# A gated linear attention ahead of two expert layers: VectorE's products of two SBUF inputs behind its scans, and the state's decay on GpSimd

## The diff under test

In `pre` both scans of each kind come first, then routing work of the chunk before, then Rq, and Kb as one product in place of two halves (so `k_ready` counts one for each unit, not two). POOL forms rkp of a unit once that unit's Kb is written, two units ahead; it does the decay of the state (`decay`) behind that, and its scatter ahead of the masks. VectorE's scan waits until the decay that reads the same Q buffer is done. In the last chunk the state's sum, its decay and the key transposes, whose result nothing reads, are left out. ScalarE's and TensorE's waits follow.

```diff
--- before.py
+++ after.py
@@ -279,7 +279,7 @@
             sp.dma_start(rtW2[:, :, :], wg2_in).then_inc(small_in, 16)
 
             def reload(u, c, b):
-                sp.wait_ge(k_ready, 2 * u + 2)
+                sp.wait_ge(k_ready, u + 1)
                 sp.wait_ge(w_checked, u + 1)
                 sp.wait_ge(rk_mult, u + 1)
                 load_unit(c, b)
@@ -368,6 +368,7 @@
             def products(u, b):
 
                 gp.wait_ge(rkw_in[b % 2], 64 * (b // 2 + 1) + 32 * (u - b))
+                gp.wait_ge(k_ready, u + 1)
                 if u >= 2:
                     gp.wait_ge(d_done, u - 1)
                 gp.tensor_tensor(rkp[:, b % 2], rk[:, b % 2, 0], rk[:, b % 2, 1], ALU.mult).then_inc(rk_mult, 1)
@@ -395,23 +396,31 @@
                         in_=rows[:, q, b, :], in_offset=None, bounds_check=SLOTS - 1, oob_is_err=False)\
                       .then_inc(landed[q][b], 16)
 
+            def decay(u, b):
+
+                gp.wait_ge(s_added, u + 1)
+                part(gp)
+                gp.tensor_tensor(St[:, b, :, 0:D], St[:, b, :, 0:D], bcast_inner(Q[:, u % LIVE].rearrange("p (a t) -> p a t", t=C1)[:, :, C], D), ALU.mult)\
+                  .then_inc(s_ready, 1)
+
             def first(u, b):
-                products(0, 0)
-                products(1, 1)
+                products(u, b)
                 masks(u, b)
 
             def step(c, u, b, nu, nb):
                 if nu is not None:
-                    masks(nu, nb)
-                if u + 2 < UNITS:
-                    products(u + 2, (b + 2) % B)
+                    products(nu, nb)
+                if c < NCHUNK - 1:
+                    decay(u, b)
                 if b == B - 1 and c > 0:
                     tokens(c - 1, c - 1, (c - 1) % 2)
                     scatter((c - 1) % 2, range(B) if c == NCHUNK - 1 else range(1))
                 elif c > 1:
                     scatter(c % 2, range(b + 1, b + 2))
-
-            each_unit(gp, 1, first, step)
+                if nu is not None:
+                    masks(nu, nb)
+
+            each_unit(gp, 2, first, step)
             tokens(NCHUNK - 1, NCHUNK - 1, (NCHUNK - 1) % 2)
             scatter((NCHUNK - 1) % 2, range(B))
 
@@ -521,7 +530,8 @@
             def step(c, u, b, nu, nb):
                 if nu is not None:
                     copy_a(nu, nb)
-                    copy_kt(nu, nb)
+                    if nu < UNITS - B:
+                        copy_kt(nu, nb)
                 if c > 0 and b == 1:
                     copy_lt(c - 1)
                 if u + 2 < UNITS:
@@ -695,15 +705,12 @@
             link(v.reciprocal(tau[:, 1:2], tau[:, 0:1]))
             v.tensor_tensor(en[:, 8:9], en[:, 7:8], tau[:, 1:2], ALU.mult).then_inc(e_ready, 1)
 
-            def pre(u, b):
-
+            def pre(u, b, route):
 
                 par, k = b % 2, u % LIVE
                 v.wait_ge(rkw_in[par], 64 * (b // 2 + 1) + 32 * (u - b))
-                def weigh(hf):
-                    v.tensor_tensor(Kb[:, k, 2 * hf:2 * hf + 2], rk[:, par, 1, 2 * hf:2 * hf + 2],
-                                    SF[:, hf * HSEG:(hf + 1) * HSEG].rearrange("p (a t) -> p a t", t=C1)[:, :, 0:C], ALU.mult).then_inc(k_ready, 1)
-
+                if u > 2:
+                    v.wait_ge(s_ready, min(u - 2, UNITS - B))
                 for hf in range(2):
                     v.tensor_tensor_scan(Q[:, k, hf * HSEG:(hf + 1) * HSEG], wb[:, par, hf * HSEG:(hf + 1) * HSEG], bank[7][:, 0:HSEG],
                                          1.0, ALU.mult, ALU.add).then_inc(q_ready, 1)
@@ -712,16 +719,14 @@
                 whole = Q[:, k].rearrange("p (a t) -> p a t", t=C1)
                 for hf in range(2):
                     v.reciprocal(bank[7][:, LASTQ + C - 1:LASTQ + HSEG - 1:C1], whole[:, 2 * hf:2 * hf + 2, C]).then_inc(iq_ready, 1)
-                    if hf == 0:
-                        v.tensor_tensor(Rq[:, k], rk[:, par, 0], whole[:, :, 0:C], ALU.mult).then_inc(r_ready, 1)
-                    else:
-                        weigh(0)
                     v.wait_ge(iq_ready, 2 * u + hf + 1)
                     top = (hf + 1) * HSEG - 2
                     v.tensor_tensor_scan(SF[:, top:(None if hf == 0 else HSEG - 1):-1], wb[:, par, top + 2:hf * HSEG + 1:-1],
                                          bank[7][:, LASTQ + HSEG - 2:LASTQ - 1:-1], 1.0, ALU.mult, ALU.add).then_inc(sf_ready, 1)
                     v.wait_ge(sf_ready, 2 * u + hf + 1)
-                weigh(1)
+                route()
+                v.tensor_tensor(Rq[:, k], rk[:, par, 0], whole[:, :, 0:C], ALU.mult).then_inc(r_ready, 1)
+                v.tensor_tensor(Kb[:, k], rk[:, par, 1], SF.rearrange("p (a t) -> p a t", t=C1)[:, :, 0:C], ALU.mult).then_inc(k_ready, 1)
 
             def spread(u, c, b):
                 v.wait_ge(v_loaded[b], 48 * (c + 1))
@@ -730,29 +735,31 @@
 
             def step(c, u, b, nu, nb):
                 par = b % 2
+
+                def route():
+                    if c > 0 and b == 2:
+                        norms1(c - 1, c - 1)
+                        choose1(c - 1)
+                    if c > 0 and b == 3:
+                        place1(c - 1, c - 1, (c - 1) % 2)
+
                 if u == 0:
                     spread(0, 0, 0)
-                if c > 0 and b == 2:
-                    norms1(c - 1, c - 1)
-                    choose1(c - 1)
                 if nu is not None:
-                    pre(nu, nb)
+                    pre(nu, nb, route)
+                else:
+                    route()
                 if u + 1 < UNITS:
                     spread(u + 1, (u + 1) // B, (b + 1) % B)
-                if c > 0 and b == 3:
-                    place1(c - 1, c - 1, (c - 1) % 2)
-
-                v.wait_ge(su_done, u + 1)
-                v.tensor_tensor(St[:, b, :, 0:D], St[:, b, :, 0:D], bank[5][:, 0:PAIRS * D].rearrange("p (a e) -> p a e", a=PAIRS), ALU.add).then_inc(s_added, 1)
-                v.wait_ge(s_added, u + 1)
-                v.tensor_tensor(St[:, b, :, 0:D], St[:, b, :, 0:D], bcast_inner(Q[:, u % LIVE].rearrange("p (a t) -> p a t", t=C1)[:, :, C], D), ALU.mult)\
-                 .then_inc(s_ready, 1)
+
+                if c < NCHUNK - 1:
+                    v.wait_ge(su_done, u + 1)
+                    v.tensor_tensor(St[:, b, :, 0:D], St[:, b, :, 0:D], bank[5][:, 0:PAIRS * D].rearrange("p (a e) -> p a e", a=PAIRS), ALU.add).then_inc(s_added, 1)
 
                 if c > 1 and b == 0:
                     v.wait_ge(rt["lt_ps"], c - 1)
                 v.wait_ge(y_done, u + 1)
                 v.wait_ge(dv_ready, u + 1)
-                v.wait_ge(s_ready, u + 1)
                 v.tensor_tensor(YT[:, c % 2, b], bank[6][:, :].rearrange("p (a t) -> p a t", a=PAIRS), dv[:, par], ALU.add).then_inc(yt_ready, 1)
 
             rt = rts[0]
@@ -851,7 +858,7 @@
 
             v.wait_ge(gp_const, 2)
             link(v.tensor_copy(oh5[:, 0, 0], accbase[:, :]))
-            each_unit(v, 2, pre, step)
+            each_unit(v, 2, lambda u, b: pre(u, b, lambda: None), step)
 
 
             split_lo(0, 0, 0)
@@ -1050,7 +1057,7 @@
             def attend(u):
 
                 k = u % LIVE
-                pe.wait_ge(k_ready, 2 * u + 2)
+                pe.wait_ge(k_ready, u + 1)
                 if u > 0:
                     pe.wait_ge(a_copied, 2 * u)
                 for a in range(PAIRS):
@@ -1082,8 +1089,8 @@
             def back(u, c, b):
 
                 pe.wait_ge(yt_ready, u + 1)
-                pe.wait_ge(kt_copied, min(u + 3, UNITS))
-                if u >= UNITS - 2:
+                pe.wait_ge(kt_copied, min(u + 3, UNITS - B))
+                if u >= UNITS - B - 2:
                     pe.wait_ge(sq_done, u)
                 for a in range(PAIRS):
                     last = pe.transpose(bank[4][:, a * C:(a + 1) * C], YT[:, c % 2, b, a, :], ident[:, :])
@@ -1120,25 +1127,29 @@
                 if nu is not None:
                     attend(nu)
                     diagonal(nu, nb)
-                    keys(nu)
+                    if nu < UNITS - B:
+                        keys(nu)
 
                 if u > 0:
                     pe.wait_ge(yt_ready, u)
+                if c > 0:
+                    pe.wait_ge(s_ready, u - B + 1)
                 for a in range(PAIRS):
                     for q in halves:
                         pe.matmul(bank[6][q, a * C:(a + 1) * C], St[q, b, a, :], Rq[q, k, a, :],
                                   start=(a == 0), stop=False, skip_group_check=True)
 
-                pe.wait_ge(kt_copied, u + 1)
                 pe.wait_ge(v_loaded[b], 48 * (c + 1))
-                if u > 0:
-                    pe.wait_ge(s_added, u)
-                for a in range(PAIRS):
-                    for hf, q in enumerate(halves):
-                        h = 2 * a + hf
-                        last = pe.matmul(bank[5][q, a * D:(a + 1) * D], KT[:, par, a, q],
```

(12 more changed lines are left out.)

## What the kernel has to compute

```python
for t in range(S):
    kt, vt, rt, wt = (k[:, :, t], v[:, :, t], r[:, :, t], w[:, :, t])
    cur = np.einsum('bhd,bhe->bhde', u[None] * kt, vt)
    y[:, :, t] = np.einsum('bhd,bhde->bhe', rt, state + cur)
    state = wt[:, :, :, None] * state + np.einsum('bhd,bhe->bhde', kt, vt)
...
x = np.ascontiguousarray(attn_out.transpose(0, 2, 1, 3)).reshape(B * S, H * D)
x = _moe_ref(x=x, **moe_kwargs)
return _moe2_ref(x=x, **moe2_kwargs)
```

## Baseline

| | before |
|---|---|
| median of 3 runs (lowest to highest) | 867.24 us (866.93 to 870.03) |
| the profiled execution's own time | 866.79 us |
| its span in the profile, mean granted TensorE clock | 865.1 us, 0.952 |
| busy PE, DVE, ACT, POOL | 756.5, 537.1, 394.5, 148.9 us |
| the first YT starts, the last YT starts (24 units) | 40.8 us, 219.5 us |
| chain that ended last, by engine | PE 62%, DVE 23%, issue 5%, ACT 3% |

### One profiled run, no edit

One profiled execution on the slowest core, in us unless ns is written; L12 is line 12 of the kernel. 1 busy time (PEld: TensorE's weight loads), 2 busy tenths in 40 slices (PEclk: granted clock), 3 DMA queues, 4 the chain that ended last, 5 costly groups with the idle time before them and its releaser, 6 DMA issues.

```text
span 865.1 us, 21623 instructions
## 1 busy us (share of the span) xinstructions
PE 756.5 (87%) x5663; PEld 666.0 (77%) x5664; DVE 537.1 (62%) x1409; ACT 394.5 (46%) x764; POOL 148.9 (17%) x177
## 2 busy tenths in 40 slices
PE   0687988989359999999999999839999999999994
PEld 0566776767348898988888888838999999989993
DVE  4999999999647557464657557445454363526621
ACT  1455656557316445363546446305444252525520
POOL 3332534435300000000000000000011001000100
PEclk9999989889769999999999999969999999999998
DMA  3554668643265334233335334133443342514110
GB/s 61 135 139 111 158 150 234 184 132 103 106 218 165 97 113 143 74 107 105 102 109 175 102 104 152 66 103 112 136 153 109 109 155 71 185 37 154 65 40 25
DMA packets 50270, 103.77 MB, mean 120 GB/s; under 512 B 7921, under 2 KB 29904, under 8 KB 50224
## 3 DMA queue, kind: packets, MB, share of 16 engines
q1 hardware_dynamic: 30080, 67.77, 26.2%
q10 hardware_dynamic: 15024, 21.17, 9.1%
q0 software_dynamic: 5120, 14.26, 4.6%
HBM read 85.73 MB, written 19.01 MB: 121 GB/s over the span
## 4 chain that ended last, share of the span: by engine, by line
PE 62%; DVE 23%; issue 5%; ACT 3%; SPq 2%; ACTq 2%; DMA 1%; DVEq 0%; another core or an unknown queue 0%; POOL 0%; POOLq 0%
PE bank L1242 17%; PE bank L1268 15%; PE bank L1276 9%; PE bank L1247 8%; PE bank L1257 5%; DVE SF L721 3%; DVE Q L708 3%; DVE Rq L716 3%; PE bank L1209 2%; PE bank L1231 2%; ACT wall L519 2%; DVE YT L756 2%; DVE dv L729 2%; DVE Kb L704 2%; DVE St L748 1%
## 5 line engine op out<-in xcount | busy, mean ns | idle before, releaser
L1242 PE MATMUL bank<-wall,xT_hi 128*128 (+1 forms) x660 | 180.8, 410 | 3.0 <-ACT xT_hi L607 3.0
L1268 PE MATMUL bank<-wall,hT_hi 128*128 x880 | 166.9, 341 | 0.7 <-ACT hT_hi L616 0.5
L1268 PEld LDWEIGHTS bank<-wall,hT_hi 128*128 128x128 f32 x880 | 154.4, 189 | 8.0 <-issue 5.6
L817 DVE TENSOR_TENSOR wall<-raw,wall 128x1024 f32 (+1 forms) x96 | 112.0, 1221 | 61.8 <-ACT wall L519 58.5
L1242 PEld LDWEIGHTS bank<-wall,xT_hi 128*128 128x128 f32 x660 | 119.9, 192 | 23.9 <-issue 2.6
L611 ACT ACTIVATE hs<-bank 128x512 f32<-128x512 f32 x110 | 65.1, 592 | 112.8 <-PE bank L1247 105.7
L519 ACT ACTIVATE wall<-raw 128x1024 f32 (+1 forms) x96 | 95.0, 1049 | 42.0 <-issue 42.0
L1247 PE MATMUL bank<-wall,xT_lo 128*128 (+1 forms) x330 | 95.5, 398 | 0.6 <-DVE xT_lo L976 0.6
L616 ACT ACTIVATE hT_hi<-bank 128x512 fp32r<-128x512 f32 x110 | 59.8, 597 | 77.4 <-PE bank L1257 77.4
L1276 PE MATMUL bank<-wall,hT_lo 128*128 x440 | 91.2, 348 | 0.0
L976 DVE TENSOR_TENSOR xT_lo<-bank,xT_hi 128x384 fp32r<-128x384 f32 x57 | 31.8, 558 | 84.6 <-ACT xT_hi L607 84.6
(11 more groups left out here) (192 smaller groups left out, 1024.3 us busy)
## 6 DMA issues: line engine op xcount, KB each, us to landing
raw<-wall_in SPq DMA_DIRECT2D x96, 512.0 KB, 3.8
xin<-sorted ACTq DMA_DIRECT2D x59, 194.0 KB
rk<-rk_in SPq DMA_DIRECT2D x48, 192.0 KB
wb<-w_in SPq DMA_DIRECT2D x48, 96.0 KB
v_in<-v_src ACTq DMA_DIRECT2D x24, 192.0 KB, 2.5
vT<-vT_in ACTq DMA_DIRECT2D x48, 96.0 KB, 2.6
sorted<-padrow SPq DMA_DIRECT2D x16, 194.0 KB, 2.2
sorted<-yrow,slot POOLq DMA_INDIRECT x28, 2.7
```

Of the source, the lines that this page charges most:

```text
L817: v.tensor_tensor(w_lo[:, slot, cols], raw[:, q], w_hi[:, slot, cols].bitcast(F32), ALU.subtract).then_inc(w_split, 1)
L1242: pe.matmul(bank[n][:, :], xT_hi[:, k, :], w[:, bass.ds(slot, 1), cols].rearrange("p o n -> p (o n)"), start=(k == 0 and w is w_hi), stop= ...
L1268: pe.matmul(bank[2][:, 0:DM], hT_hi[:, j, :], w[:, bass.ds(slot, 1), W2 + j * DM:W2 + (j + 1) * DM].rearrange("p o n -> p (o n)"), start=( ...
```

## Forecast, written ahead of the run

VectorE was taken to bound attention, TensorE close behind: 1.1 us a unit over some 22 units is 24 us, three quarters 18, plus about 2 for the last state; 867 - 20 = 847 us, range 836 to 861.

## Measured

The edit saved 2.2% of the run time.

The changed kernel takes 847.81 us (median of 4 runs, 846.10 to 849.58) against 867.09 us before (now the median of 4 runs): a ratio of 0.9778, 95% interval 0.9760 to 0.9796. It is faster by 19 us.

A forecast was written before the change was run, and what follows sets the result against it.

The forecast's parts named there:

- VectorE sets the pace and TensorE is close behind: In attention's middle, VectorE was taken as the pace at 47.58 of 50 us busy, TensorE next at 42.02.
- The products stretch beside POOL: VectorE's two-SBUF-input products Rq and Kb slow beside POOL's work; separating them returns 0.42 us and 0.27 us a unit.
- With POOL's products held until Kb is done, and its masks falling beside the scans: POOL's new order in attention, expected to give back 0.42 us on Rq and 0.27 us on Kb a unit.
- The decay's move: The state's decay leaves VectorE for POOL: 0.36 us, with its wait some 0.4 us a unit.
- I take three quarters: Discount on attention's 24 us gain (1.1 us a unit over some 22 units), leaving 18 us.
- TensorE's slack: TensorE's idle time in attention, only about 1.2 us a unit, taken to limit how much gain arrives.
- the ring of waits: Each attention unit loops through TensorE, ScalarE's copy and POOL's masks; a reason for taking 18 us of 24.
- The last state: Last four units skip key transposes and state products, saving about 2 us more.
- The strongest rival: Next r, k, w loads land late behind rkp; scans wait 1 to 1.5 us a unit, about 875 us; slower: 0.06.

## Review

### Why the prediction was right

The forecast was 847 us, and 847.81 was measured. The main cause of the gain is that Rq and Kb, VectorE's two products with both inputs in SBUF, no longer meet POOL's masks and rkp: Rq went from 1253 to 695 ns and Kb from 2 x 544 to 710. The part of the change that does most of it is VectorE's own order, scans first. With that order alone (Kb in one product and the routing work behind the scans included), POOL untouched, the kernel took 850.7 us, and the last YT started at 202.7 us, against 202.5 with the whole change and 219.5 before. And with VectorE's order kept but rkp released beside Rq and Kb the kernel took 860.8 us. The hold, the decay's move and the last state together added only 2.9 us to the order, and the two 95% intervals overlap.

Point by point:

- "VectorE sets the pace and TensorE is close behind" was right. VectorE's row shortened, and TensorE's idle time before the A product went from 18.1 us in 15 units to 4.2 in 17.
- The products stretch beside POOL: right, and larger than summed. I took 0.42 us for Rq and 0.27 for Kb; the means fell by 0.56 and 0.38. About 0.13 us of Kb's part is the fusion, an estimate from rows: one undisturbed product of 512 elements takes 0.69 us and not twice the half's 0.41. It was not run by itself.
- The small routing steps stood beside POOL's work as well, and the sum had nothing for them. Three steps in a row, of 4 elements a partition each, took 482, 554 and 1213 ns in their means before, and 163, 162 and 170 after, behind the scans: some 1.75 us a chunk, or 8 us of VectorE's row over five chunks, about as much as Kb gave. The costliest of them, before and after, 72 to 196 us:

```profile
L773 DVE TENSOR_SCALAR r<-r 128x4 f32<-128x4 f32 x4 | 4.9, 1213 | 0.1
L780 DVE TENSOR_SCALAR r<-r 128x4 f32<-128x4 f32 x5 | 0.9, 170 | 0.2
```

- "With POOL's products held until Kb is done, and its masks falling beside the scans" was named as what separates them. The masks beside the scans, and with them rkp, carried it, and the hold was hardly needed. The hold alone took the kernel to 857.4 us, about half of the gain, for it moves rkp onto VectorE's decay (358 to 638 ns). Taking the hold out of the changed kernel even gave 844.1 us. It paid only where the scan's waits were lifted too: 836.8 us with it and 844.2 without. VectorE's order alone puts the scans, which have one operand in PSUM, where POOL works.
- The decay's move was priced at 0.4 us a unit by its row of before. It is worth 6 us in all (853.7 with the decay back on VectorE), but by another sum: with rkp held the decay would take 755 ns there, and against that stands a new wait, 6.8 us in 16 units, of the scan for POOL's decay.
- "I take three quarters", for TensorE's slack and the ring of waits: the amount fitted, the reason only in part. From the first to the last YT VectorE's busy time fell by 30.8 us, 1.34 a unit, and 0.72 a unit arrived. The rest was new idle time of VectorE itself, 14.3 us, most of it the scan's waits for POOL's decay and for the load of r and k (10.9 us in 16 units). TensorE had more to give: with a fourth Q buffer and w loaded earlier the units came every 6.47 us, not 7.05, and the kernel took 836.8 us. Its matmuls were shorter there too, 284 ns for one of the A product against 325 before, at a granted clock of 1.00 in the stretches where it had been 0.93.
- The last state: 2 us forecast; left out alone it gave 1.6 us, with an interval that nearly reaches zero.
- The strongest rival, loads that land late because rkp is formed later, was real in kind: the scan waits 4.1 us in 16 units for r and k. That is 0.26 us a unit and not the 1 to 1.5 that 875 us needed.

So the mechanism was right, and that the number came within 1 us is partly luck, for two errors cancel: the gain on VectorE's row was larger than summed, and the loss behind it was in VectorE's waits rather than in TensorE's limit.

### What to carry to other kernels

Before moving work between VectorE and POOL, mark on the timeline which instructions of VectorE read only SBUF, small ones too, and which read an operand from PSUM, and lay POOL's work beside the latter. Reordering one engine may do it without a new semaphore: here VectorE's order alone took the kernel from 867 to 850.7 us, and the whole change to 847.8. A new wait that holds an engine back needs its buffers checked in the same step: here the decay's read of Q and the load behind rkp took 0.7 us a unit, and lifting the first of the two alone showed nothing (847.0 us), where lifting both gave 11 us (836.8).

### What the runs showed of the hardware

POOL and VectorE take turns by whole instructions. In the kernel with rkp released beside the products, rkp started inside a Rq of 0.69 us and took 1.71 us, where it takes 1.27 alone; Kb, which started at 106.88 and would have ended at about 107.57, ended at 108.64, 0.55 us after rkp. In the kernel before, a Rq that started at 163.86 ended at 166.23, again 0.55 us after rkp's end at 165.68, having stood behind the last of the masks and all of rkp. The Trainium skill, SBUF — State Buffer, "SBUF: two separate sides", states this as an exclusive lock on a port pair that the two engines share: whichever starts first has it for the whole instruction, and a VectorE instruction with two SBUF inputs takes part in it against a GpSimd instruction that reads SBUF. The traces agree, for the products and for the masks.

A small step with one input, in SBUF, waited as well. In the kernel before, a scalar step of 4 elements a partition, 0.17 us otherwise, ended at 79.51 with rkp, which ended at 79.49:

```profile
78.22 1.27 POOL L373 TENSOR_TENSOR rkp<-rk 128x512 f32<-128x512 f32 x1
78.30 1.21 DVE L773 TENSOR_SCALAR r<-r 128x4 f32<-128x4 f32 x1
```

VectorE's instructions with one operand in PSUM did not stretch: beside the same masks and rkp the scans took 0.69 us, and the state's sum 0.35 us beside rkp.

Moving an instruction from VectorE to POOL made it longer (the decay, 358 ns undisturbed on VectorE, 517 on POOL) and the kernel, with POOL's hold in it, faster all the same (853.7 to 847.8 us): on VectorE it would have taken 755 ns beside rkp, and POOL had the time, busy 25.71 of 50 us after.
